# The decay table's two loads are issued from ScalarE's queue instead of SyncE's

### What is the reference?

```python
# q, k, v: (2, 8, 768, 64); w_in: (512, 2048); w_out: (2048, 512)
gamma = 1.0 - 2.0 ** (-5.0 - np.arange(H))
for t in range(S):
    state = gamma * state + einsum('bhd,bhe->bhde', k[:, :, t], v[:, :, t])
    y[:, :, t] = einsum('bhd,bhde->bhe', q[:, :, t], state) / sqrt(D)
x = y.transpose(0, 2, 1, 3).reshape(1536, 512)
h = x @ w_in;  x = (max(h, 0) + log1p(exp(-abs(h)))) @ w_out     # layer 1: softplus
h = x @ w_in2; x = (h * clip(h + 3, 0, 6) / 6) @ w_out2          # layer 2: hard swish
```

### What was edited?

ScalarE issues both table loads as its first two instructions, ahead of its activation table load; SyncE's row keeps all other loads in their order. Semaphores, addresses and sizes stay.

```diff
@@ sync @@
-            def load_table(first, last, landed):
-                sp.dma_start(table[:, first:last], table_in[:, first:last]).then_inc(landed, 16)
-
...
             load_qk(0)
-            load_table(T_MASK, T_WIDTH, mask_landed)
             load_kv(0)
-            load_table(T_QDEC, T_MASK, q_decay_landed)
             load_qk(1)
@@ scalar @@
+            def load_table(first, last, landed):
+                act.dma_start(table[:, first:last], table_in[:, first:last]).then_inc(landed, 16)
+
...
+            load_table(T_MASK, T_WIDTH, mask_landed)
+            load_table(T_QDEC, T_MASK, q_decay_landed)
             act.preload_act_table_set("natural_log_exp_and_others")
             round_x(0)
```

### Where does the old version spend its time?

One profiled execution on the slowest core, in us unless ns is written; L12 is line 12 of the kernel. 1 busy time (PEld: TensorE's weight loads), 2 busy tenths in 40 slices (PEclk: granted clock), 3 DMA queues, 4 the chain that ended last, 5 costly groups with the idle time before them and its releaser, 6 DMA issues.

```text
span 553.0 us, 7879 instructions
## 1 busy us (share of the span) xinstructions
PE 545.8 (99%) x2940; PEld 449.0 (81%) x2940; DVE 396.4 (72%) x604; ACT 276.6 (50%) x455; POOL 179.9 (33%) x208
## 2 busy tenths in 40 slices
PE   7999999999999999999999999999999999999997
PEld 6877777888888888888888888888888888888886
DVE  2776666888978777778666566778788888877653
ACT  1566463766877877766223432544544444434211
POOL 2723310017665666500000000007666777600000
PEclk9999999999999999999999999999999999999999
DMA  8775541223222212222234223232224112222522
GB/s 298 297 244 158 201 160 43 92 93 100 57 78 74 72 49 70 77 78 76 80 110 139 91 82 108 77 114 79 76 76 152 59 57 76 76 78 50 179 76 77
DMA packets 24902, 58.46 MB, mean 106 GB/s; under 512 B 2080, under 2 KB 2080, under 8 KB 24864
## 3 DMA queue, kind: packets, MB, share of 16 engines
q1 hardware_dynamic: 24864, 57.95, 32.2%
HBM read 54.79 MB, written 3.15 MB: 105 GB/s over the span
## 4 chain that ended last, share of the span: by engine, by line
PE 95%; DMA 2%; DVE 1%; SPq 0%; issue 0%; ACT 0%; POOL 0%; DVEq 0%; POOLq 0%
PE psum L955 30%; PE psum L957 30%; PE psum L956 30%; PE psum L898 2%; PE psum L949 2%; DMA qk_lead<-qk_in 1%; PE psum L936 1%; DMA stage<-weights_in 1%; PE psum L916 1%; DVE probs_lead L685 0%; DVE w_in L660 0%; POOL q_dec L443 0%; DVE x_lo L709 0%; SPq L350 0%; SPq L341 0%
## 5 line engine op out<-in xcount | busy, mean ns | idle before, releaser
L955 PE MATMUL psum<-g_hi,w_out 128*128 128x512 f32 x384 | 150.1, 391 | 0.0
L956 PE MATMUL psum<-g_lo,w_out 128*128 128x512 f32 x384 | 149.4, 389 | 0.0
L957 PE MATMUL psum<-g_hi,w_out 128*128 128x512 f32 x384 | 149.4, 389 | 0.0
L790 DVE TENSOR_TENSOR sums_h<-psum,sums_h 128x512 f32<-128x512 f32 x96 | 64.5, 686 | 44.6 <-PE psum L957 44.6
L453 POOL TENSOR_TENSOR sums<-stage 128x256 f32<-128x256 f32 x16 | 14.7, 917 | 240.6 <-DMA stage<-weights_in 240.6
L955 PE MATMUL psum<-form_hi,w_in 128*128 128x512 f32 x224 | 87.1, 389 | 0.0
L956 PE MATMUL psum<-form_lo,w_in 128*128 128x512 f32 x224 | 87.1, 389 | 0.0
L957 PE MATMUL psum<-form_hi,w_in 128*128 128x512 f32 x224 | 87.1, 389 | 0.0
L955 PEld LDWEIGHTS psum<-g_hi,w_out 128*128 128x128 f32 x384 | 72.1, 188 | 15.9 <-issue 1.2
L957 PEld LDWEIGHTS psum<-g_hi,w_out 128*128 128x128 f32 x384 | 72.1, 188 | 15.0
L956 PEld LDWEIGHTS psum<-g_lo,w_out 128*128 128x128 f32 x384 | 72.1, 188 | 14.8
(11 more groups left out here) (98 smaller groups left out, 782.3 us busy)
## 6 DMA issues: line engine op xcount, KB each, us to landing
stage<-weights_in SPq DMA_DIRECT2D x80, 512.0 KB, 3.8
qk<-qk_in SPq DMA_DIRECT2D x16, 256.0 KB, 3.5
kv<-kv_in SPq DMA_DIRECT2D x6, 512.0 KB, 3.6
qk_lead<-qk_in SPq DMA_DIRECT2D x8, 256.0 KB, 7.5
kv_lead<-kv_in SPq DMA_DIRECT2D x4, 512.0 KB, 8.3
out_t<-raw_b SPq DMA_DIRECT2D x8, 256.0 KB, 4.6
out_t<-g_c SPq DMA_DIRECT2D x4, 256.0 KB, 2.1
table<-table_in SPq DMA_DIRECT2D x1, 518.0 KB, 6.1
```

Of the source, the lines that this page charges most:

```text
L790: dve.tensor_tensor(to, a, b, op).then_inc(combined, 1)
L955: pe.matmul(to, w[0], x[0], start=start, stop=False)
L956: pe.matmul(to, w[0], x[1], start=False, stop=False)
L957: return pe.matmul(to, w[1], x[0], start=False, stop=stop)
```

### How fast was the old version?

| | |
|---|---|
| time, median of 3 runs | 554.71 us |
| profiled execution | 554.74 us, span 553.0 us |
| TensorE busy | 545.8 us (99%) |
| VectorE, ScalarE, GpSimd busy | 396.4, 276.6, 179.9 us |
| the one hardware queue | 57.95 MB, 32.2% of 16 DMA engines |
| granted clock of TensorE | 0.9 or more in each of 40 slices |

### What happened to the run time?

The kernel needs nearly the same time, 0.24% more.

The changed kernel takes 556.56 us (median of 11 runs, 555.77 to 557.18) against 555.14 us for the kernel before (11 runs, 554.58 to 555.53): ratio 1.0024, 95% interval 1.0016 to 1.0032, which is 1.4 us slower. The forecast was 554.6 us in a range of 553.7 to 555.4.

A forecast was written before the change was run, and what follows sets the result against it. TensorE was taken to bound the kernel, busy 545.8 of 553.0 us, so only the start could give time. A 0.2 us credit against a feared q-decay delay left 0.1 us down: 554.6 us, range 553.7 to 555.4.

The forecast's parts named there:

- the landing of chunk 1's q: At the start, its load, issued at 3.06 us, holds the chain for 7.38 us; the change lets it issue about 0.9 us sooner.
- the table's sharing: The q-decay table shares engines with k and v of chunk 0; taking 256 KB of their turn costs 0.75 us.
- its sum: Bytes ahead of chunk 1's q: 512 KB q and k, 518 KB mask, 512 KB k and v, 256 KB q decay.
- the 0.2 us that it credited: Gain credited from filling thin DMA slices with a second queue, out of at most about 1.1 us hidden.
- the two thin slices: DMA slices of 151 and 250 GB/s around 3.4 to 5.6 us, the only ones a second queue could fill.
- the feared term: GpSimd's k_dec would start near 10.0 instead of 9.25 us and end at 11.0, half a microsecond after q_dec could have started.
- a few tenths of delay on the mask's path: Mask delays of a few tenths of a microsecond are absorbed, since the next step waits for q_dec anyway.
- 6.67 and 1.55 us of waiting: DVE waits 6.67 us for the mask, TensorE 1.55 us for the probabilities; the path was given little weight.
- The strongest way to the other side: Two queues share evenly; k and v of chunk 0 and q of chunk 1 land late together: 555.9 us; slower 0.10.

### Why was the prediction wrong?

The prediction expected the time to stay, 0.1 us down at 554.6 us, with the landing of chunk 1's q as the wait that counts. The measured time is 556.56 us.

**The main cause.** The change made the kernel 1.4 us slower because the table's 774 KB, issued by ScalarE at 0.73 us, share the DMA engines with the first load of all, q and k of chunk 0, which was issued at 0.74 us. The first scores started at 6.99 instead of 4.46 us. TensorE, idle for 2.88 us, then ran the matmuls that follow at a lower rate: 8 filling matmuls, which only keep it busy, placed between the scores and the output of chunk 0, took 3.50 instead of 2.05 us, and the output started at 11.65 instead of 9.15 us. The first full matmul of the feed-forward layer came 1.46 us later (26.49 instead of 25.03 us), and the stretch from there to the end did not change (527.81 us against 527.97), so this went into the time. With 8 more warm-up matmuls ahead of the scores, and nothing else altered, the scores still started at 7.03 us, but the fill took 2.05 us again, and the changed kernel ran at 1.0000 of the kernel before (0.9992 to 1.0008). With the 8 filling matmuls moved ahead of the scores it ran at 0.9981; the same move made to the kernel before gave 0.9990.

**The step that failed.** The prediction took the table's sharing to fall on k and v of chunk 0 and on q of chunk 1. The 512 KB of q and k of chunk 0 stood in its sum only as bytes ahead of chunk 1's q; that this load could itself land late it put at nothing, without a reason, though in the kernel before it had been issued 0.9 us ahead of the mask (0.74 and 1.64 us). In the kernel before, the two loads of q and k were the first in one row, and the scores had them at 4.46 us. With the table in a second queue that order was gone: the mask landed at 5.8 us, before q and k, and 2 us earlier than VectorE had got it before the change (7.81 us). With one queue and the mask issued ahead of q and k the kernel took 1.0024 of before, just what the change took; so the second queue is only the means by which the order was lost. The Trainium skill, "DMA: Bandwidth & Descriptors", section "Issuing engines are not separate DMA queues", says that loads started from different engines interleave on the same 16 DMA engines; this trace agrees, with first scores that start 2.53 us later.

**What it had right.** The steps that it looked at did come earlier, by more than the 0.2 us that it credited. The rate of the two thin slices between 3.4 and 5.6 us rose from 151 and 250 to 351 and 379 GB/s, and GpSimd's decay of q for chunk 1 started at 9.54 instead of 10.57 us. Its first decay of k started at 8.54 us, where the prediction feared 10.0 instead of 9.25: the feared term had the wrong sign. But TensorE came too late to use this. Even at its old time, 11.84 us, the decayed q would have been ready before ScalarE came to round it at 13.41 us, behind the late output of chunk 0.

The prediction also said that a few tenths of delay on the mask's path, which leads to the output of chunk 0, would be absorbed, since the next step waits for the decayed q anyway. That held, and with more: of the 2.50 us by which the output was late, 1.46 us reached the first full matmul. Between these two points TensorE was idle for 0.93 us in the kernel before and for 0.24 us in the changed one. That is 0.69 of the 1.04 us absorbed; the rest is a shorter busy time (14.60 instead of 14.95 us), for which no run shows the reason.

**What it did not see on TensorE.** It does not mention the filling matmuls. In the kernel before they ended at 7.6 us, ahead of the probabilities at 9.1 us, and were free. Behind late scores the same matmuls end at 11.7 us, 1.9 us after the probabilities (9.76 us). The prediction named 6.67 and 1.55 us of waiting for mask and probabilities and found little weight in them; it weighed a late mask, but not late scores.

**The strongest way to the other side**, which it put at 555.9 us, was k and v of chunk 0 and q of chunk 1 landing late together. The time lies 0.7 us above that, but it came by another way: GpSimd, which waits for k, could start its first decay 0.7 us earlier than before.

**What stays open.** The kernel before was not run with the longer warm-up, so part of what that edit gave back could be its own. No run undid the one suspected step cleanly. With the table issued only when q of chunk 0 had landed, the scores started at 4.55 us, but the mask landed at 11.1 us and the kernel took 1.0046 of before. With the table issued at 1.21 instead of 0.73 us it took 1.0004 (0.9995 to 1.0014); that fits, but the one traced execution still had its scores at 6.33 us. And TensorE's slow stretch takes two forms in the traces. In one the scores take 1.30 us and the granted clock falls to 0.50 behind them; in the other the scores already take 2.08 us, nearly double the 1.16 us, once even after a gap of only 0.43 us, and the clock column reads 1.00 while they run. The first form is the traced run of the changed kernel, at 556.10 us below its median; its mean granted clock of 0.997 is shared by one other run of the 11. The median run reads 1.000, so it did not have that fall. The only traced run with slow scores, a mean of 1.000 and the same loss (one queue, mask first, 556.97 us) has the second form. That most runs of the changed kernel have it too is likely, but none of them was traced, and what decides the form is not known.

### What carries over to other kernels?

A load that is moved to a second queue does not only leave the first; here it started together with what had been ahead of it, and took bandwidth from the load that was needed first. Before moving one, ask which load gates the first work, and whether the moved one is needed as soon: the mask lay ready at 5.8 us and was first used at 8.47 us, because the scores waited for the load that it had slowed. And look where matmuls stand that only keep TensorE busy: the 8 behind the late scores stood in the way and ran slowly (1.0024 of the kernel before), while ahead of the wait the same 8 cost nothing (0.9981, and 0.9990 in the kernel before).

### What did the runs show of the hardware?

- The column of the granted clock reads 1.00 at the start of every trace here, but the 6 warm-up matmuls took 2.93 us (0.49 us each) and the 8 filling ones of the kernel before 2.05 us (0.26 us each). The start runs at about half the later rate, and only the durations show it. The Trainium skill, "TensorE: Matmul & The Clock Gate", section "What's actually happening", says that the slow level is the default and that activity lifts it; the durations agree, the column does not show it.
- A load issue that stands behind the activation table load in ScalarE's program went out at 0.76 us, while the activation table load ran from 0.73 to 2.01 us. With a wait ahead of it, the first table load went out at 1.21 us (waiting for VectorE's constants) and at 3.39 us (waiting for q of chunk 0).
- A load issued late into a second queue did not go first: 518 KB took 5.1 us to land when issued at 0.73 us, and 7.7 us when issued at 3.39 us, with the loads of chunks 0 and 1 already issued on the other queue.
